# Expert weights in one slot with fixed addresses instead of two slots chosen by a register

## The edit

`we_hi` and `we_lo` have one slot each, with addresses that are known when the kernel is built; unnamed tiles keep the other tiles where they were. Each quarter has its own semaphore for the high part and for the low part. When tile t is the last of its expert, quarters 0 and 1 are rewritten for the next expert after the hidden layer of t, and quarters 2 and 3 after its output layer. The table holds one flag per tile ("the last of its expert, and another follows"). The hidden layer takes its blocks of w1 in order (both halves of block c before block c+1) and waits for quarter 0 before block 0 and for quarter 1 before block 2; the output layer waits for quarters 2 and 3 in the same way. SyncE reloads a quarter of `we_raw` when the low part of that quarter has been made.

```diff
-        we_hi = sb("we_hi", [P, 2, WE], F32R)
+        we_hi = sb("we_hi", [P, WE], F32R)
+        sb("free_behind_we_hi", [P, WE])
+        we_lo = sb("we_lo", [P, WE], F32R)
...
-                            sp.wait_ge(we_lo_done, n - NQ + 1)
+                            sp.wait_ge(we_lo_done[q], k)
...
             def expert_hidden(t, i, k):
-                pe.wait_ge(we_lo_done, k * NQ + 2)
                 pe.wait_ge(xg_lo_done, t + 1)
                 if not (isinstance(t, int) and t == 0):
                     pe.wait_ge(h_relu, t)
-                slot = k % 2
-                for n in range(2):
-                    m = 0
-                    for c in range(CD):
+                for c in range(CD):
+                    if c % 2 == 0:
+                        pe.wait_ge(we_lo_done[c // 2], k + 1)
+                    for n in range(2):
                         at = c * FF2 + n * 512
-                        for v, w in ((xg_hi, we_hi), (xg_hi, we_lo), (xg_lo, we_hi)):
-                            last = nc.tensor.matmul(PS[:, n, :], v[:, i, c, :], weights(w, slot, at),
-                                                    start=(m == 0), stop=(m == 3 * CD - 1))
+                        for m, (v, w) in enumerate(((xg_hi, we_hi), (xg_hi, we_lo), (xg_lo, we_hi))):
+                            last = nc.tensor.matmul(PS[:, n, :], v[:, i, c, :], w[:, at:at + 512],
+                                                    start=(c == 0 and m == 0), stop=(c == CD - 1 and m == 2))
...
             def expert_out(t, i, k):
-                pe.wait_ge(we_lo_done, k * NQ + NQ)
...
                 for c in range(CF2):
+                    if c % 4 == 0:
+                        pe.wait_ge(we_lo_done[2 + c // 4], k + 1)
...
             def split_next(t, quarters):          # ScalarE
                 k = act.value_load(tile_ei[0:1, bass.ds(t, 1)], min_val=0, max_val=NE - 1)
-                for q in quarters:
-                    due = act.value_load(due_i[0:1, q, bass.ds(t, 1)], min_val=0, max_val=1)
-                    with act.If(due > 0):
+                due = act.value_load(due_i[0:1, bass.ds(t, 1)], min_val=0, max_val=1)
+                with act.If(due > 0):
+                    for q in quarters:
+                        if q < 2:
+                            act.wait_ge(h_mm, t + 1)
+                        else:
+                            act.wait_ge(e_mm, t + 1)
                         act.wait_ge(ld_we[q], (k + 2) * 16)
-                        nc.scalar.activation(we_hi[:, bass.ds((k + 1) % 2, 1), q * WQ:(q + 1) * WQ],
-                                             we_raw[:, q:q + 1, :], ACT.Copy).then_inc(we_hi_done, 1)
+                        nc.scalar.activation(we_hi[:, q * WQ:(q + 1) * WQ], we_raw[:, q, :],
+                                             ACT.Copy).then_inc(we_hi_done[q], 1)
...
             def expert_tile(t, i):                # ScalarE
+                later = not (isinstance(t, int) and t == 0)
+                if later:
+                    split_next(t - 1, (2,))
                 copy_h(t)
-                if isinstance(t, int) and t == 0:
-                    split_next(0, W1_QUARTERS)
-                split_next(t, W2_QUARTERS)
-                split_next(t + 1, W1_QUARTERS)
+                if later:
+                    split_next(t - 1, (3,))
+                else:
+                    split_next(0, (0, 1))
                 relu(t + 1)
                 copy_x(t + 2, i)
+                split_next(t + 1, (0, 1))
...
             def expert_tile(t, i):                # VectorE
+                later = not (isinstance(t, int) and t == 0)
+                if later:
+                    split_next(t - 1, (2,))
                 copy_h(t)
-                if isinstance(t, int) and t == 0:
-                    split_next(0, W1_QUARTERS)
-                split_next(t, W2_QUARTERS)
-                split_next(t + 1, W1_QUARTERS)
+                if later:
+                    split_next(t - 1, (3,))
+                else:
+                    split_next(0, (0, 1))
                 copy_x(t + 2, i)
+                split_next(t + 1, (0, 1))
                 scale_y(t, i)
```

More of the change, by code:

```diff
@@ L37 @@
 WQ = WE // NQ
-W1_QUARTERS, W2_QUARTERS = (0, 1), (2, 3)
 JOBS_AT = [[f] for f in range(CF1 - 2)] + [[CF1 - 2, CF1 - 1], [CF1, CF1 + 1]]
@@ L170, in bass_attention_two_moe @@
         ctx = second
-        we_hi = sb("we_hi", [P, 2, WE], F32R)
-        table = ExitStack()
-        ctx = table
-        sb("over_we_lo_0", [P, WE])
+        we_hi = sb("we_hi", [P, WE], F32R)
+        sb("free_behind_we_hi", [P, WE])
+        we_lo = sb("we_lo", [P, WE], F32R)
         sel_a = sb("sel_a", [P, NT, TAB], F32R)
         sel_b = sb("sel_b", [P, NT, P], F32R)
-        table.close()
-        ctx = second
-        we_lo = sb("we_lo", [P, 2, WE], F32R)
+        sb("free_behind_sel", [P, WE - NT * TAB - NT * P])
         we_raw = sb("we_raw", [P, NQ, WQ])
@@ L207, in bass_attention_two_moe @@
         te2 = sb("te2", [P, TAB, NE])
-        due_g = te2[:, :, :].rearrange("p t e -> p (t e)")[:, 0:NQ * TAB].rearrange("p (q t) -> p q t", q=NQ)
         t_first = sb("t_first", [P, TAB])
@@ L211, in bass_attention_two_moe @@
         t_more = sb("t_more", [P, TAB])
-        due_f = sb("due_f", [P, NQ, TAB])
-        due_i = sb("due_i", [P, NQ, TAB], I32)
+        due_f = sb("due_f", [P, TAB])
+        due_i = sb("due_i", [P, TAB], I32)
         tile_n = sb("tile_n", [P, 1], I32)
@@ L255, in bass_attention_two_moe @@
         ld_we = [sem(f"ld_we{q}") for q in range(NQ)]
-        we_hi_done, we_lo_done = sem("we_hi_done"), sem("we_lo_done")
+        we_hi_done = [sem(f"we_hi_done{q}") for q in range(NQ)]
+        we_lo_done = [sem(f"we_lo_done{q}") for q in range(NQ)]
         gathered = [sem("gathered0"), sem("gathered1")]
@@ L353, in _ @@
                     for q in range(NQ):
-                        n = k * NQ + q
                         if k:
-                            sp.wait_ge(we_lo_done, n - NQ + 1)
+                            sp.wait_ge(we_lo_done[q], k)
                         if q < 2:
@@ L423, in _ @@
             nc.gpsimd.tensor_tensor(norm[:, :], ssq[:, :], half[:, :], ALU.pow).then_inc(root_done, 1)
-            pool.wait_ge(we_hi_done, 1)
-            nc.gpsimd.tensor_tensor(we_lo[:, 0, 0:WQ], we_raw[:, 0, :], we_hi[:, 0, 0:WQ].bitcast(F32),
-                                    ALU.subtract).then_inc(we_lo_done, 1)
+            pool.wait_ge(we_hi_done[0], 1)
+            nc.gpsimd.tensor_tensor(we_lo[:, 0:WQ], we_raw[:, 0, :], we_hi[:, 0:WQ].bitcast(F32),
+                                    ALU.subtract).then_inc(we_lo_done[0], 1)
             pool.wait_ge(routed, 1)
@@ L679, in transpose_x @@
                 last.then_inc(xt_mm, 1)
-            def weights(half, slot, at):
-                return half[:, bass.ds(slot, 1), at:at + 512].rearrange("p a f -> p (a f)")
             def expert_hidden(t, i, k):
-                pe.wait_ge(we_lo_done, k * NQ + 2)
                 pe.wait_ge(xg_lo_done, t + 1)
@@ L689, in expert_hidden @@
                     pe.wait_ge(h_relu, t)
-                slot = k % 2
-                for n in range(2):
-                    m = 0
-                    for c in range(CD):
+                for c in range(CD):
+                    if c % 2 == 0:
+                        pe.wait_ge(we_lo_done[c // 2], k + 1)
+                    for n in range(2):
                         at = c * FF2 + n * 512
-                        for v, w in ((xg_hi, we_hi), (xg_hi, we_lo), (xg_lo, we_hi)):
-                            last = nc.tensor.matmul(PS[:, n, :], v[:, i, c, :], weights(w, slot, at),
-                                                    start=(m == 0), stop=(m == 3 * CD - 1))
-                            m += 1
+                        for m, (v, w) in enumerate(((xg_hi, we_hi), (xg_hi, we_lo), (xg_lo, we_hi))):
+                            last = nc.tensor.matmul(PS[:, n, :], v[:, i, c, :], w[:, at:at + 512],
+                                                    start=(c == 0 and m == 0), stop=(c == CD - 1 and m == 2))
                 last.then_inc(h_mm, 1)
@@ L716, in expert_out @@
                     pe.wait_ge(y_scaled, t - 1)
-                slot = k % 2
                 m = 0
                 for c in range(CF2):
+                    if c % 4 == 0:
+                        pe.wait_ge(we_lo_done[2 + c // 4], k + 1)
                     at = CD * FF2 + c * DM
                     for v, w in ((ht_hi, we_hi), (ht_hi, we_lo), (ht_lo, we_hi)):
-                        last = nc.tensor.matmul(PS[:, 4 + i, :], v[:, c, :], weights(w, slot, at),
+                        last = nc.tensor.matmul(PS[:, 4 + i, :], v[:, c, :], w[:, at:at + 512],
                                                 start=(m == 0), stop=(m == 3 * CF2 - 1))
@@ L898, in _, with split_expert @@
                 store_y(B, t, 2)
[L900 to L905, removed]
+            def split_expert(q):
```

(61 more changed lines are left out.)

## What the kernel has to compute

```python
N, D, E, F = (4608, 512, 8, 1024)        # here N is 4352, the rows that the dense block returns
expert_idx = np.argmax(logits, axis=1)
gate_w = probs[np.arange(N), expert_idx]
for e in range(E):
    mask = expert_idx == e
    if not mask.any():
        continue
    h = np.maximum(x[mask] @ w1[e], 0.0)
    out[mask] = gate_w[mask, None] * (h @ w2[e])
```

## Baseline

| what | value |
|---|---|
| median of 3 runs | 1406.59 us (1405.0 to 1406.65) |
| the profiled execution's own time | 1406.78 us |
| its span, first to last instruction | 1405.0 us |
| mean granted TensorE clock | 0.986 of full speed |
| TensorE products busy | 1370.0 us (98% of the span) |
| VectorE, ScalarE, GpSimd busy | 620.4, 539.2, 206.7 us |
| products of the expert stage: L696, L722 | 15% and 15% of the chain that ended last |

### One profiled run, no edit

The page is one execution under the profiler, slowest core; times in us unless marked ns, Lnnn a source line. Parts: engine busy times, 40 slices in busy tenths (PEclk is TensorE's granted clock), DMA queues, the critical chain, the costliest instruction groups (busy, mean ns, idle before and its releaser), DMA issues.

```text
span 1405.0 us, 23689 instructions
## 1 busy us (share of the span) xinstructions
PE 1370.0 (98%) x6885; PEld 1106.1 (79%) x6886; DVE 620.4 (44%) x1313; ACT 539.2 (38%) x860; POOL 206.7 (15%) x322
## 2 busy tenths in 40 slices
PE   7999999999999999999999998799999999999997
PEld 5777787787777877877878887678888878888886
DVE  4544545544544554554453356753222273223521
ACT  3554534435435345345344353132221263223521
POOL 2110000000000000000000001423323263233432
PEclk9999999999999999999999999799999999999999
DMA  5230001001001000000000000542111163212301
GB/s 171 103 91 17 31 17 46 15 1 46 15 1 46 16 15 31 16 15 31 15 0 30 1 31 16 195 158 105 39 43 45 37 253 118 101 45 92 103 33 39
DMA packets 66835, 78.11 MB, mean 56 GB/s; under 512 B 44624, under 2 KB 44656, under 8 KB 66672
## 3 DMA queue, kind: packets, MB, share of 16 engines
q1 hardware_dynamic: 51744, 40.39, 9.2%
q0 software_dynamic: 9984, 28.34, 6.0%
q10 hardware_dynamic: 5072, 8.93, 1.8%
HBM read 59.81 MB, written 18.89 MB: 56 GB/s over the span
## 4 chain that ended last, share of the span: by engine, by line
PE 93%; DVE 3%; ACT 1%; issue 1%; DMA 1%; SPq 0%; POOL 0%; ACTq 0%; DVEq 0%; POOLq 0%
PE PS L599 27%; PE PS L583 26%; PE PS L696 15%; PE PS L722 15%; PE PS L707 2%; PE PS L520 1%; PE PS L678 1%; PE PS L538 1%; PE PS L561 1%; PE PS L544 1%; DVE sel_b L1271 1%; PE PS L568 1%; PE PS L549 0%; PE PS L553 0%; DMA relu_g<-in_x_dram 0%
## 5 line engine op out<-in xcount | busy, mean ns | idle before, releaser
L1076 DVE TENSOR_TENSOR g_lo<-relu_g,g_hi 128x512 fp32r<-128x512 f32 (+1 forms) x144 | 95.4, 663 | 394.7 <-ACT g_hi L831 394.6
L818 ACT ACTIVATE relu_g<-PS 128x512 f32<-128x512 f32 (+1 forms) x144 | 82.7, 574 | 411.7 <-PE PS L583 398.0
L599 PE MATMUL PS<-wout_hi,g_hi 128*128 128x512 f32 x544 | 224.3, 412 | 2.0 <-DVE g_lo L1076 1.9
L583 PE MATMUL PS<-xt_hi,win_hi 128*128 128x512 f32 (+1 forms) x576 | 218.6, 380 | 0.0
L583 PE MATMUL PS<-xt_hi,win_lo 128*128 128x512 f32 (+1 forms) x576 | 218.3, 379 | 0.0
L583 PE MATMUL PS<-xt_lo,win_hi 128*128 128x512 f32 (+1 forms) x576 | 217.9, 378 | 0.0
L599 PE MATMUL PS<-wout_hi,g_lo 128*128 128x512 f32 x544 | 213.0, 392 | 0.0
L599 PE MATMUL PS<-wout_lo,g_hi 128*128 128x512 f32 x544 | 212.1, 390 | 0.0
L1084 DVE CUSTOM_DVE_ANT_0 junk<-y_sb,emb 128x512 bf16<-128x512 f32 x256 | 176.0, 688 | 6.3 <-DVE logit_blk L1084 2.0
L599 PEld LDWEIGHTS PS<-wout_hi,g_hi 128*128 128x128 f32 x544 | 102.2, 188 | 42.5 <-issue 22.0
L696 PE MATMUL PS<-we_hi,xg_hi 128*128 (+1 forms) x312 | 126.8, 407 | 1.8 <-DVE xg_lo L1320 1.4
(11 more groups left out here) (219 smaller groups left out, 1802.8 us busy)
## 6 DMA issues: line engine op xcount, KB each, us to landing
we_raw<-in_moe_w_dram SPq DMA_DIRECT2D x28, 1024.0 KB, 5.4
moe_rows<-y_sb ACTq DMA_DIRECT2D x32, 256.0 KB, 2.2
x_tok<-in_x_dram SPq DMA_DIRECT2D x60, 128.0 KB, 2.5
y_sb<-in_moe_w_in_dram POOLq DMA_DIRECT2D x8, 512.0 KB, 3.8
y_sb<-in_moe_w_out_dram POOLq DMA_DIRECT2D x8, 512.0 KB, 3.8
emb<-in_moe_expert_emb_dram SPq DMA_DIRECT2D x1, 2048.0 KB, 7.9
x_g<-moe_rows,gather_idx POOLq DMA_INDIRECT x42, 3.6
gate_g<-gates,gather_idx POOLq DMA_INDIRECT x40, 2.4
```

Source lines behind the costliest of these rows:

```text
L583: last = nc.tensor.matmul(PS[:, f % 2, 0:n], w[:, c, f * P:(f + 1) * P], v[:, c, 0:n], start=(m == 0), stop=(m == 3 * CD - 1))
L599: last = nc.tensor.matmul(PS[:, YB + t, :], v[:, f % 2, t * P:(t + 1) * P], w[:, f, :], start=(f == 0 and m == 0), stop=(f == CF1 - 1 and ...
L818: nc.scalar.activation(relu_t[:, 0:n], PS[:, f % 2, 0:n], ACT.Relu).then_inc(relu_done, 1)
L1076: nc.vector.tensor_tensor(g_lo[:, f % 2, 0:n], g_full[:, 0:n], g_hi[:, f % 2, 0:n].bitcast(F32), ALU.subtract).then_inc(glo_done, 1)
```

## A guess before measuring

TensorE was taken to bound the kernel where the change acts. From 1406.6 us, minus 1 for a stall that goes, plus 1 for changes of expert, nothing for fixed addresses: about 1406 us, range 1394 to 1411.

## On the chip

Run time went up by 0.8%.

The kernel with one slot takes 1417.26 us (median of 4 runs, 1416.23 to 1417.71), against 1406.01 us for the kernel before in the same session. The ratio is 1.008, with a 95% interval of 1.0062 to 1.0097: slower by 11 us, or 0.8%: little, but clear of the noise, and outside the range of the prediction. The profiled execution took 1416.23 us, with a span of 1414.5 us.

The account below looks back on a forecast made before the run.

Parts of the forecast that it names:

- Fixed addresses bring nothing: TensorE's products: the register for the slot is probably innocent of the 233 ns spacing, so nothing is counted for removing it.
- The rival that I had named: TensorE's expert products: spacing falls to 227 ns, minus 12 us, plus 2 of stalls, 1396.5 us; any faster result had 0.37.
- The rewriting of a quarter is just in time: Change of expert: quarter 0 is rewritten in 6.8 us with hand-offs, against 6.9 us until the next hidden layer.
- I count 0 to 0.5 us a change, 0 to 3 us in all: Six changes of expert: cost of rewriting the single slot's quarters between one expert's last hidden layer and the next's first.
- The stall that goes, about 1 us: Hidden stall in the kernel before: about 1 us comes back, set against the cost of the changes of expert.

## Afterwards

### Why the prediction was wrong

The forecast was 1406 us, no change, with a range of 1394 to 1411; the kernel took 1417.26 us, against 1406.01 before. What failed is the price put on a change of expert: at one change TensorE stood still for 9.5 us, because a load of weights was issued late, and it then ran at half clock, 11.4 us together.

**Fixed addresses bring nothing: right.** The argument was that the hidden layer of tile 0 had a constant slot already and its products stood 234 ns apart all the same. After the change 24 output products take 5.60 us as before. With the loads in another order (below), the kernel takes 1404.17 us with fixed addresses and 1403.53 us with a register for the slot, its products at 5.59 us for 24. The rival that I had named, 12 us back because products would come as close as the 227 ns of the dense block, did not come.

**The rewriting of a quarter is just in time: right.** With one slot, a quarter of the weights may be split into its high and low part for the next expert only when the last hidden layer of this one has ended. I had reckoned 6.8 us from there to a finished quarter 0, against 6.9 us until TensorE wants it. At the first change the hidden layer ended at 1114.4 us, VectorE finished quarter 0 at about 1120.5 and TensorE came at 1121.1 to 1121.4: 6.1 us, so the estimate was a little high. At five of the six changes TensorE does not wait for weights at all.

**"I count 0 to 0.5 us a change, 0 to 3 us in all": wrong.** That sum held the split and the engines' order, but took it for given that the raw weights of the next expert, as loaded from memory, lie ready in their buffers. At five of the six changes they do (ScalarE waits for no load there), also behind the sixth expert, which has a single tile. But two experts in a row, the second and the third, have one tile of 12.5 us each. The main cause of the slower time is the order of the loads on SyncE: all four quarters of an expert (0 and 1 of w1, 2 and 3 of w2) before those of the next. The fourth expert's quarter 0 stood behind the third's quarter 3, whose buffer became free only when the second's output weights had been split, after the first expert's last output layer. So the load was issued at 1142.68 us although its own buffer was free at about 1133; it landed 8.9 us later, and ScalarE and VectorE added 1.9 and 2.3 us. TensorE stood still for 9.5 us. With only the order of these loads changed, so that the next expert's w1 quarters go ahead of this expert's w2 quarters, the load was issued 9.4 us earlier in the sequence, the hole was gone, and the kernel took 1404.17 us instead of 1417.26. Of these 13 us, 11.4 lie in the stretch of the two short experts; 1.3 or so more lie ahead of it, where nothing was changed. That it was the order and not the mass of transfers is shown by the run in which w2 loads after the first expert brought half of their bytes: the load was issued at the same point, landed 0.4 us sooner, and the wait was still 9.0 us.

Two slots had hidden this order. Before the change the first split for the second expert started at 923 us, 199 us ahead of its use; after it, none started before 1116 us, and the work for two short experts fell into one stretch.

**A term that the sum did not hold: the clock behind a hole.** After 9.5 us of idleness the granted clock was 0.50, that is 1.2 GHz, and the first products stood 0.43 us apart instead of 0.23; from its first product to the next instruction's the hidden layer took 7.3 us instead of 5.7. With 36 dummy products in the hole the granted clock was 1.00, and with quarter 1 as late as before the layer took 5.7 us. So a hole of 9.5 us cost 11.4. The Trainium skill, page "TensorE: Matmul & The Clock Gate", section "What's actually happening", states that the engine has just these two clocks and that the slower one is its default until activity releases it; this trace agrees: 0.50 was granted behind the idle time, with products 0.43 us apart, and 1.00 once products had run, with 0.23 us.

**The stall that goes, about 1 us: right in size, but not in this kernel.** The kernel before had a hole of 0.97 us at the start of the fourth expert. In the changed kernel the hole of 9.5 us stands in its place. Only with the w1 loads first does it go: through the stretch of the two short experts that kernel needs 30.6 us, and the kernel before 31.8.

What stays open: what sets the landing time of 8.5 to 8.9 us; why the part ahead of the expert stage ends up to 1.6 us earlier in one profiled execution than in another; why the dense block's products stand 227 ns apart and the experts' 233; and what two slots would take with the loads in the new order, which no run tried.

### What to carry to other kernels

When buffering is made shallower, do not price only the new hand-over between the engines; follow each load back to the moment when it can be issued, for the shortest piece of work that the data can bring, two of them in a row. Loads that one engine issues in program order start no earlier than the slowest wait ahead of them (9.4 us were lost so here): put them in the order in which their buffers come free and their data is wanted. And before work is spent on fixed addresses, look for a stretch of the trace that already has them.

### What was not expected of the hardware

- Matrix products whose expert weights are addressed by a register cost nothing extra here: 5.59 us for 24 with a register, 5.60 without.
- 80 float32 products of 128 x 128 on the identity are 160 records and take 17.87 us, 0.22 us a product; transposes of the same size, float32 too, take 0.11 us each (eight in 0.87 us).
- Halving the bytes of the w2 loads, two of which stood right ahead of a 1 MB load, made it land only 0.4 us sooner (8.45 against 8.88 us).
